# Reordering the opening of a fused attention and two-layer MLP kernel: group 0's main rows signalled first, pair 0's products ahead of pair 1's, a third term of group 1 summed by TensorE

## The chip, the cores and the metric

One core of a Trainium2 chip. The metric is the device time of one execution in microseconds (us); a kernel's time is the median of its runs.

## What is computed

x is (2, 4096, 192), weight_gen (2, 4096, 8, 7). All is float32, with 8192 tokens.

```python
w = exp(weight_gen - max) / (sum + 1e-9)          # softmax over the 7 taps
a[b, s, h*24 + g] = sum_k w[b, s, h, k] * x_pad[b, s + k, h*24 + g]   # 6 zero rows of padding
h = a.reshape(8192, 192) @ moe_w_in               # (192, 2048)
y = (relu(h) ** 2) @ moe_w_out                    # (2048, 192)
h2 = y @ moe2_w_in
out = (h2 * sigmoid(1.702 * h2)) @ moe2_w_out
```

## The kernel before

**Tiling.** The 8192 tokens are 16 groups of 512 (partition p holds 64 consecutive tokens, a group 4 of them). Each group goes through attention on VectorE (DVE), is turned so that features lie on partitions, and then through two layers (RELU2, GELU). A layer's 2048 hidden columns are 8 pairs of 2 chunks of 128. Every float32 value is split into a high part (fp32r) and the rest, its low part, and a product is made as high x high, high x low and low x high. The 192 features are 128 main rows and 64 rest rows. In a tile xin there are four planes: X_HI, X_LO (main rows, high and low), X_REST and X_TWIN (rest rows, high and low, in both halves of the partitions). TensorE (PE) works in half-array matmuls: one on partitions 0 to 63 (`low`), one on 64 to 127 (`high`), which run beside each other on different banks. Two such matmuls are called a slot in the prediction.

**Order of the work.** The lists of `opening` (L52), `a_round` (L65) and `closing` (L80) say for every engine in which order it takes the steps: "xT" (make the four planes of a group), "pair" (one pair of a layer), "fold"/"split" (turn the first layer's sum into the planes of the second), "out". PE is software-pipelined by two pairs: `both_products` (L817) makes the hidden products of pair s interleaved with the output products of pair b = s - 2: 18 hidden matmuls, 20 output ones. For a pair, ACT takes the hidden sum from PSUM (Relu, L482), makes the high part of its square (L487) and the square (L491), and DVE makes the low part g_lo (L612), which PE waits for after 9 of its 19 slots (L865); ten slots follow. PE may overwrite a hidden bank once ACT has taken pair s - 2 (`slot_free`).

**The opening.** PE waits for the identity, then `keep_warm(WARM)` (L899, L941) makes 22 matmuls of the identity, each two passes of float32 in the trace. DVE makes the softmax of group 0 and then its seven products window x probs (L683), from k = 6 down to 0, each into a tile of its own; they need the group's own rows of x (own_in), from k = 5 on the near halo rows (near_in), from k = 2 on the far ones (far_in). PE turns each product by 8 transposing passes that add up in the two banks of acc[RELU2] (`turn_term`, L886: part 0 the main rows, part 1 the rest), with one keep_warm matmul after each of the first six (`x_product_0`, L903), and signals x_product_done after the last. ACT copies X_HI (L506), X_TWIN (L507) and X_REST (L509); DVE makes X_LO (L621) and the low rest rows (L624). `lead_products` (L728) then makes the hidden products of pairs 0 and 1 side by side, each step for both pairs, and the crossed halves (low rows into chunk 1, high rows into chunk 0) last: first pair 0's, then pair 1's. `lead_done` holds PE until the earlier matmuls into the same bank are through.

**Weights.** Sixteen pieces (L224) go through four buffers of `work`: SP loads piece q, ACT makes its high part (`hi_piece`), DVE its low part (`lo_piece`), and SP waits for that before it loads piece q + 4 (L391). Dictionaries say behind which pair an engine does which piece: HI_AFTER, LO_BEFORE (L228 to L232). ACT does pieces 0 to 2 before xT (HI_BEFORE_X). PE waits for a piece's low part by `piece_split`.

**Group 1's attention.** 13 operations on DVE (7 products L303, 6 sums L316) are dealt out ahead of g_lo of pairs 0 to 6 (ATTENTION_1_BEFORE, L234); the last sum is left out, because PE adds the last two terms as it turns them (`x_product_1`, L914). That stands between pair 6's and pair 7's products, on PE's own time. The rest of the program (rounds 0 to 13 and the closing) has one round per group, and the change does not touch it, save that `attention` counts one step less for group 1.

**Loads.** SP issues in this order (L360 to L389): logits of group 0, near halos 0 and 1, piece 0, four far halos, piece 1 (three DMAs), logits of group 1, pieces 2 and 3, the window of group 1. ACT issues group 0's own rows, then near halos 2 and 3 (L537 to L540).

Of the kernel before, what the change touches and what calls it, by code (L numbers as in the profile page):

```python
# [32 lines left out]
WARM = 22  # L33
FILL = 3
# [61 lines left out]
def build(nc, x, weight_gen, w_ins, w_outs, out):  # L96
# [18 lines left out]
    with ExitStack() as ctx:  # L115
# [72 lines left out]
        x_product_done = sem("x_product_done")  # L188
        x_turned = sem("x_turned")
# [41 lines left out]
        LO_BEFORE = {1: (3,), 2: (4, 5), 4: (6,), 7: (7, 8), 8: (9,), 9: (10,), 10: (11,), 11: (12,)}  # L231
        LO_IN_ROUND = {0: (13,), 7: (14,), 8: (15,)}  # L232

        ATTENTION_1_BEFORE = {0: (0, 3), 1: (3, 4), 2: (4, 5), 3: (5, 7), 4: (7, 9), 5: (9, 11), 6: (11, 12)}  # L234
# [56 lines left out]
        STEPS = 2 * K - 2  # L291
        SHUFFLES = 16 * 24
        STORES = 16 * 24

        def attention(g, row0, part=(0, 2 * K - 1)):


            before = (g - 1) * STEPS
# [57 lines left out]
        def _(sp):  # L356
# [23 lines left out]
            load_piece(0)  # L380
            for p0, p1 in HALOS:
                load_far(sp, p0, p1)
            load_piece(1)
            sp.dma_start(probs[:, TG * LOGITS:2 * TG * LOGITS],
                         wg_dram[:, TG * LOGITS:2 * TG * LOGITS]).then_inc(logits_in[1], 16)
            for q in range(2, 4):
                load_piece(q)
# [23 lines left out]
            sp.wait_ge(attn_step, STEPS)  # L411
# [40 lines left out]
        def x_arrived(eng, s):  # L452
            if turned_by_pe(s):
                eng.wait_ge(x_product_done, s.g + 1)
            else:
                eng.wait_ge(raw_in, (s.g - 1) * SHUFFLES)

# [11 lines left out]
        def _(act):  # L469
# [30 lines left out]
            def do(s, opened=False):  # L500
                if s.what == "pair":
                    do_pair(s, opened)
                elif s.what == "xT":
                    x_arrived(act, s)
                    xt, (main, rest2) = xin[s.x], x_planes(s)
                    nc.scalar.activation(by_half(xt[:, X_HI, :]), main, ACT.Copy).then_inc(x1_hi, 1)  # L506
                    nc.scalar.activation(by_half(xt[HALF:P, X_TWIN, :]), rest2, ACT.Copy).then_inc(x1_twin, 1)  # L507
# [28 lines left out]
            act.sem_inc(out_ready, 1)  # L536
            act.dma_start(window[:, PAD:PAD + TG, :].rearrange("p t d -> p (t d)"),  # L537
                          x_dram[:, 0:TG * D]).then_inc(own_in, 16)
            for p0, p1 in HALOS[2:]:
                load_near(act, p0, p1)  # L540
# [3 lines left out]
            for s in opening():  # L544
                do(s, opened=True)
                if s.what == "xT" and s.g == 0:
                    hi_piece(3)
                    exps(1)
                if s.what == "pair":
                    for q in HI_AFTER.get(s.n, ()):  # L550
                        hi_piece(q)
# [22 lines left out]
        def _(dve):  # L574
# [40 lines left out]
            def do(s, opened=False):  # L615
                if s.what == "pair":
                    do_pair(s, opened)
                elif s.what == "xT":
                    xt, (main, rest2) = xin[s.x], x_planes(s)
                    dve.wait_ge(x1_twin if opened else x1_hi, s.g + 1)  # L620
# [63 lines left out]
            for q in range(2):  # L684
                lo_piece(q)
            for s in opening():
                if s.what == "pair":
                    for q in LO_BEFORE.get(s.n, ()):
                        lo_piece(q)
                    if s.n == 0:  # L690
                        softmax_start(1)
                        lo_piece(2)
                        quotients(1)
# [29 lines left out]
        def _(pe):  # L723
# [4 lines left out]
            def lead_products(both):  # L728
# [13 lines left out]
                def lead(s, m):  # L742
                    half(s, low, 0, m, start=m == 0)
                    half(s, high, 1, m, start=m == 0)

                pe.wait_ge(x1_hi, 1)
                lead(both[0], 0)
                piece_split(pe, 0)
                lead(both[0], 1)
# [240 lines left out]
```

## Time and profile before

| | |
|---|---|
| median of 3 runs | 1132.44 us (1131.97 to 1133.02) |
| the profiled execution | 1132.9 us, its span 1130.9 us |
| PE busy | 1123.8 us (99%) |
| DVE busy | 719.4 us (64%) |
| ACT busy | 665.2 us (59%) |
| chain that ended last | PE 99%, DVE 1% |

The span runs from the first instruction to the last, and all times in views count from its start. PE is the matmul engine; SP only issues DMAs here. Matmuls of a group in the timeline are merged ("x8"), so that a group's length holds the end of its last matmul, which lies beside the next group's start. The profile numbers an instruction by its line; Here these are the numbers of the kernel before.

### The profile page before, as it was taken

How to read it: one execution, taken by the hardware profiler on the slowest of the kernel's cores; microseconds unless marked ns; L12 is line 12 of the kernel's file. 1: busy time of each engine (PE TensorE's matmuls, PEld its weight loads, DVE VectorE, ACT ScalarE, POOL GpSimd, SP SyncE). 2: the span in 40 equal slices, each digit the busy share in tenths (PEclk: the TensorE clock that was granted, in tenths of full speed). 3: DMA queues.
4: the chain of work that ended last, by engine and by line, in shares of the span. 5: the costliest groups of instructions: out<-in, count | busy, mean ns of one | idle time of the engine just before them, and what ended most of it. 6: DMA issues, size and time to landing. Idle time of an engine off the chain costs nothing.

```text
span 1130.9 us, 25341 instructions
## 1 busy us (share of the span) xinstructions
PE 1123.8 (99%) x9854; PEld 930.4 (82%) x9854; DVE 719.4 (64%) x869; ACT 665.2 (59%) x705; POOL 3.1 (0%) x9
## 2 busy tenths in 40 slices
PE   8999999999999999999999999999999999999998
PEld 7888888888888888888888888888888888888887
DVE  7887584755848567584775847658475684845432
ACT  5875665546565565655556565565665656655544
POOL 1000000000000000000000000000000000000000
PEclk9999999999999999999999999999999999999999
DMA  6520101001010100101001010010101101000001
GB/s 173 150 89 12 44 9 49 14 14 45 7 46 14 49 14 6 43 14 49 14 9 43 10 49 14 12 44 7 48 14 28 32 6 44 14 14 15 1 4 26
DMA packets 78687, 36.46 MB, mean 32 GB/s; under 512 B 58060, under 2 KB 75468, under 8 KB 78536
## 3 DMA queue, kind: packets, MB, share of 16 engines
q1 hardware_dynamic: 78282, 35.41, 11.9%
q10 hardware_dynamic: 382, 0.74, 0.2%
q8 instruction: 15, 0.25, 0.1%
q14 instruction: 8, 0.07, 0.0%
HBM read 24.30 MB, written 6.29 MB: 27 GB/s over the span
## 4 chain that ended last, share of the span: by engine, by line
PE 99%; DVE 1%; ACT 0%; issue 0%; POOL 0%; POOLq 0%
PE hidden L827 41%; PE acc L846 20%; PE acc L838 20%; PE acc L842 10%; PE hidden L831 5%; PE hidden L901 1%; PE acc L894 1%; DVE term L284 0%; DVE g_lo L612 0%; PE acc L782 0%; DVE attn L284 0%; PE acc L785 0%; PE acc L791 0%; PE acc L790 0%; PE acc L789 0%
## 5 line engine op out<-in xcount | busy, mean ns | idle before, releaser
L827 PE MATMUL hidden<-xin,win 64*128 64x512 f32 x4064 | 698.3, 386 | 0.2 <-ACT first L482 0.2
L838 PE MATMUL acc<-g_hi,wout 64*128 64x512 f32 x2032 | 541.5, 386 | 0.0
L827 PEld LDWEIGHTS hidden<-xin,win 64*128 64x128 f32 x4064 | 472.6, 184 | 80.3 <-ACT first L482 0.6
L612 DVE TENSOR_TENSOR g_lo<-gate,g_hi 128x1024 fp32r<-128x1024 f32 x256 | 313.5, 1225 | 232.7 <-ACT g_hi L498 226.5
L838 PEld LDWEIGHTS acc<-g_hi,wout 64*128 64x128 f32 x2032 | 373.8, 184 | 39.8 <-issue 0.2
L842 PE MATMUL acc<-g_lo,wout 64*128 64x512 f32 x1016 | 311.4, 386 | 1.2 <-DVE g_lo L612 1.2
L846 PE MATMUL acc<-g_lo,wout 64*128 64x512 f32 x1016 | 311.4, 386 | 0.0
L846 PE MATMUL acc<-g_hi,wout 64*128 64x512 f32 x1016 | 311.3, 386 | 0.0
L482 ACT ACTIVATE first<-hidden 128x1024 f32<-128x1024 f32 x128 | 131.5, 1027 | 201.4 <-PE hidden L827 200.3
L494 ACT ACTIVATE gate<-hidden 128x1024 f32<-128x1024 f32 x128 | 131.2, 1025 | 194.4 <-PE hidden L827 193.3
L842 PEld LDWEIGHTS acc<-g_lo,wout 64*128 64x128 f32 x1016 | 186.9, 184 | 21.6 <-DVE g_lo L612 1.7
L846 PEld LDWEIGHTS acc<-g_hi,wout 64*128 64x128 f32 x1016 | 186.9, 184 | 19.9
L846 PEld LDWEIGHTS acc<-g_lo,wout 64*128 64x128 f32 x1016 | 186.9, 184 | 19.8
L610 DVE CAST g_hi<-gate 128x1024 fp32r<-128x1024 f32 x122 | 84.5, 693 | 127.2 <-ACT gate L491 127.2
L491 ACT ACTIVATE gate<-first 128x1024 f32<-128x1024 f32 x128 | 135.9, 1062 | 6.0
L498 ACT ACTIVATE g_hi<-gate 128x1024 fp32r<-128x1024 f32 x128 | 135.9, 1062 | 4.1
L831 PE MATMUL hidden<-xin,tail 64*128 64x512 f32 x508 | 99.0, 386 | 0.0
L284 DVE TENSOR_TENSOR term<-window,probs 128x768 f32<-128x768 f32 x92 | 87.6, 954 | 3.9
L316 DVE TENSOR_TENSOR attn<-attn,term 128x768 f32<-128x768 f32 x89 | 84.7, 952 | 0.0
L831 PEld LDWEIGHTS hidden<-xin,tail 64*128 64x128 f32 x508 | 47.6, 184 | 10.0
L506 ACT ACTIVATE xin<-raw 128x512 fp32r<-128x512 f32 x14 | 8.9, 632 | 34.8 <-DMA raw<-term 34.8
L621 DVE TENSOR_TENSOR xin<-raw,xin 128x512 fp32r<-128x512 f32 x14 | 9.7, 692 | 26.5 <-ACT xin L506 26.5
(83 smaller groups left out, 360.2 us busy)
## 6 DMA issues: line engine op xcount, KB each, us to landing
window<-x SPq DMA_DIRECT2D x14, 960.0 KB, 4.8
out<-work SPq DMA_DIRECT2D x360, 16.0 KB, 1.4
raw<-term SPq DMA_DIRECT2D x336, 16.0 KB, 1.8
work<-moe_w_out SPq DMA_DIRECT2D x8, 384.0 KB, 3.5
work<-moe_w_in SPq DMA_DIRECT2D x4, 512.0 KB, 5.8
probs<-weight_gen SPq DMA_DIRECT2D x1, 1568.0 KB, 9.5
work<-moe_w_in SPq DMA_DIRECT2D x4, 256.0 KB, 4.5
work<-moe_w_in SPq DMA_DIRECT2D x8, 128.0 KB, 4.9
```

What stands on the lines that cost most here:

```text
L284: return eng.tensor_tensor(dst.rearrange("p t (h g) -> p t h g", h=H), xs, w.to_broadcast([P, t1 - t0, H, G]), ALU.mult)
L316: last = nc.vector.tensor_tensor(total, total, term[:, k % 2, :, :], ALU.add)
L482: nc.scalar.activation(first[:, s.k, :], hidden_of(s), ACT.Relu).then_inc(hidden_taken, 1)
L491: nc.scalar.activation(gate[:, s.k, :], first[:, s.k, :], ACT.Square).then_inc(squared, 1)
L494: nc.scalar.activation(gate[:, s.k, :], hidden_of(s), ACT.Gelu_apprx_sigmoid).then_inc(hidden_taken, 1)
L498: nc.scalar.activation(g_hi[:, s.k, :], gate[:, s.k, :], ACT.Copy).then_inc(hi_done[GELU], 1)
L612: nc.vector.tensor_tensor(g_lo[:, s.k, :], gate[:, s.k, :], g_hi[:, s.k, :], ALU.subtract).then_inc(g_ready, 1)
L827: return nc.tensor.matmul(hidden[:, s.k, chunk, :], w[rows, wi, odd if place else even], xt[rows, xi, :], start=start, stop=stop)
L831: return nc.tensor.matmul(hidden[:, s.k, chunk, :], last_lo[rows, s.j, :], xt[rows, xi, :], start=False, stop=False)
L838: return nc.tensor.matmul(acc[b.acc][:, 0, :], wo[rows, 2 * b.j + c, wcols], g_hi[rows, b.k, c * N:(c + 1) * N], start=start, stop=False)
L842: return nc.tensor.matmul(acc[b.acc][:, 0, :], wo[rows, 2 * b.j + c, 0:P], g_lo[rows, b.k, c * N:(c + 1) * N], start=False, stop=stop)
L846: return nc.tensor.matmul(acc[b.acc][:, 1, :], wo[rows, 2 * b.j + c, P:2 * P], g[rows, b.k, c * N:(c + 1) * N], start=start, stop=stop)
```

## The change

Seven edits, all in the opening:

1. WARM is 17 instead of 22, FILL 1 instead of 3, and the keep_warm(1) between the terms of group 0 goes.
2. `turn_term` signals x_main_done after the main rows of the last term and x_product_done after the rest rows. ACT's X_HI waits for the first, its X_TWIN for the second; DVE's X_LO waits for X_HI alone (x1_hi) instead of the twin.
3. `lead_products` finishes pair 0 first, with three steps of pair 1 between where pair 0 would wait; pair 1's other steps follow.
4. DVE: the low part of piece 1 moves from ahead of xT to behind it, that of piece 3 from ahead of pair 1 to ahead of pair 0 (behind piece 2), the quotients of group 1 from ahead of pair 0 to ahead of pair 1.
5. Group 1's attention is dealt out anew: none ahead of pair 0, and one sum less. PE turns three terms instead of two.
6. ACT: exps(1) moves from before pair 0 to behind it, and its two near halo loads ahead of group 0's own rows.
7. SP: piece 0 goes behind the far halos, piece 2 ahead of group 1's logits.

```diff
@@ -30,8 +30,8 @@
 PAIRS = 8
 FIRST_N = 12
 BY_SQUARE = 6
-WARM = 22
-FILL = 3
+WARM = 17
+FILL = 1
 QUAD = 32
 ATTENTION_AT = {1: (0, 2), 2: (2, 4), 3: (4, 6), 4: (6, 9), 5: (9, 12), 6: (12, 13)}
 TURN_AT = 6
@@ -186,6 +186,7 @@
         attn_ready = sem("attn_ready")
         sum_step = sem("sum_step")
         x_product_done = sem("x_product_done")
+        x_main_done = sem("x_main_done")
         x_turned = sem("x_turned")
         raw_in = sem("raw_in")
         hidden_done = sem("hidden_done")
@@ -228,10 +229,10 @@
         HI_BEFORE_X = (0, 1, 2)
         HI_AFTER = {0: (4,), 1: (5,), 2: (6,), 4: (7,), 5: (8,), 6: (9,), 7: (10,), 8: (11,), 9: (12,), 10: (13,)}
         HI_IN_ROUND = {0: (14,), 2: (15,)}
-        LO_BEFORE = {1: (3,), 2: (4, 5), 4: (6,), 7: (7, 8), 8: (9,), 9: (10,), 10: (11,), 11: (12,)}
+        LO_BEFORE = {2: (4, 5), 4: (6,), 7: (7, 8), 8: (9,), 9: (10,), 10: (11,), 11: (12,)}
         LO_IN_ROUND = {0: (13,), 7: (14,), 8: (15,)}
 
-        ATTENTION_1_BEFORE = {0: (0, 3), 1: (3, 4), 2: (4, 5), 3: (5, 7), 4: (7, 9), 5: (9, 11), 6: (11, 12)}
+        ATTENTION_1_BEFORE = {1: (0, 2), 2: (2, 3), 3: (3, 6), 4: (6, 8), 5: (8, 11)}
 
         def piece_split(eng, q):
 
@@ -289,13 +290,14 @@
                    attn[:, :, :].rearrange("p t d -> p (t d)")]
 
         STEPS = 2 * K - 2
+        STEPS_1 = STEPS - 1
         SHUFFLES = 16 * 24
         STORES = 16 * 24
 
         def attention(g, row0, part=(0, 2 * K - 1)):
 
 
-            before = (g - 1) * STEPS
+            before = (g - 1) * STEPS - (0 if isinstance(g, int) and g == 1 else STEPS - STEPS_1)
             total = attn[:, :, :]
 
             def mul(k):
@@ -377,14 +379,13 @@
                 for c in range(2):
                     sp.dma_start(swapped[:, :, c, :], src[:, :, 1 - c, :]).then_inc(piece_in[q % 4], 16)
 
-            load_piece(0)
             for p0, p1 in HALOS:
                 load_far(sp, p0, p1)
-            load_piece(1)
+            for q in range(3):
+                load_piece(q)
             sp.dma_start(probs[:, TG * LOGITS:2 * TG * LOGITS],
                          wg_dram[:, TG * LOGITS:2 * TG * LOGITS]).then_inc(logits_in[1], 16)
-            for q in range(2, 4):
-                load_piece(q)
+            load_piece(3)
             sp.dma_start(window[:, PAD + TG:, :].rearrange("p t d -> p (t d)"),
                          x_dram[:, TG * D:2 * TG * D]).then_inc(window_in, 16)
             for q in range(4, 16):
@@ -408,7 +409,7 @@
                         sp.dma_start(raw[row:row + QUAD, a // 4, P * q:P * q + P], src).then_inc(raw_in, 16)
 
             FIRST = (2 * TG - PAD) * D
-            sp.wait_ge(attn_step, STEPS)
+            sp.wait_ge(attn_step, STEPS_1)
             load_window(slice(FIRST, FIRST + (TG + PAD) * D))
             with sp.Fori(0, ROUNDS - 1) as i:
                 shuffle(i + 2)
@@ -451,7 +452,7 @@
 
         def x_arrived(eng, s):
             if turned_by_pe(s):
-                eng.wait_ge(x_product_done, s.g + 1)
+                eng.wait_ge(x_main_done, s.g + 1)
             else:
                 eng.wait_ge(raw_in, (s.g - 1) * SHUFFLES)
 
@@ -504,6 +505,8 @@
                     x_arrived(act, s)
                     xt, (main, rest2) = xin[s.x], x_planes(s)
                     nc.scalar.activation(by_half(xt[:, X_HI, :]), main, ACT.Copy).then_inc(x1_hi, 1)
+                    if turned_by_pe(s):
+                        act.wait_ge(x_product_done, s.g + 1)
                     nc.scalar.activation(by_half(xt[HALF:P, X_TWIN, :]), rest2, ACT.Copy).then_inc(x1_twin, 1)
                     act.wait_ge(x1_twin, s.g + 1)
                     nc.scalar.activation(xt[0:HALF, X_REST, :], xt[HALF:P, X_TWIN, :],
@@ -534,10 +537,10 @@
 
             act.sem_inc(out_summed, 1)
             act.sem_inc(out_ready, 1)
+            for p0, p1 in HALOS[2:]:
+                load_near(act, p0, p1)
             act.dma_start(window[:, PAD:PAD + TG, :].rearrange("p t d -> p (t d)"),
                           x_dram[:, 0:TG * D]).then_inc(own_in, 16)
-            for p0, p1 in HALOS[2:]:
-                load_near(act, p0, p1)
             exps(0)
             for q in HI_BEFORE_X:
                 hi_piece(q)
@@ -545,8 +548,9 @@
                 do(s, opened=True)
                 if s.what == "xT" and s.g == 0:
                     hi_piece(3)
-                    exps(1)
                 if s.what == "pair":
+                    if s.n == 0:
+                        exps(1)
                     for q in HI_AFTER.get(s.n, ()):
                         hi_piece(q)
 
@@ -617,7 +621,7 @@
                     do_pair(s, opened)
                 elif s.what == "xT":
                     xt, (main, rest2) = xin[s.x], x_planes(s)
-                    dve.wait_ge(x1_twin if opened else x1_hi, s.g + 1)
+                    dve.wait_ge(x1_hi, s.g + 1)
                     nc.vector.tensor_tensor(by_half(xt[:, X_LO, :]), main, by_half(xt[:, X_HI, :]),
                                             ALU.subtract).then_inc(x1_lo, 1)
                     dve.wait_ge(x1_twin, s.g + 1)
@@ -681,15 +685,17 @@
                     dve.wait_ge(far_in, 16 * 4)
                 to = TERMS_0[k].rearrange("p (t d) -> p t d", t=TG)
                 attention_mul(nc.vector, 0, k, to, 0, 0, TG).then_inc(term_done, 1)
-            for q in range(2):
-                lo_piece(q)
+            lo_piece(0)
             for s in opening():
                 if s.what == "pair":
                     for q in LO_BEFORE.get(s.n, ()):
                         lo_piece(q)
                     if s.n == 0:
+                        lo_piece(1)
                         softmax_start(1)
                         lo_piece(2)
+                        lo_piece(3)
+                    if s.n == 1:
                         quotients(1)
                     if s.n in ATTENTION_1_BEFORE:
                         a, b = ATTENTION_1_BEFORE[s.n]
@@ -739,36 +745,47 @@
                     return nc.tensor.matmul(hidden[:, s.k, chunk, :], win[s.layer][rows, wi, cols], xt[rows, xi, :],
                                             start=start, stop=stop)
 
-                def lead(s, m):
+                def straight(s, m):
                     half(s, low, 0, m, start=m == 0)
-                    half(s, high, 1, m, start=m == 0)
-
+                    return half(s, high, 1, m, start=m == 0)
+
+                def crossed(s, m, stop=False):
+                    half(s, low, 1, m, stop=stop)
+                    return half(s, high, 0, m, stop=stop)
+
+                def tails(s, stop=False):
+                    nc.tensor.matmul(hidden[:, s.k, 0, :], tail[s.layer][low, s.j, :], xt[low, X_REST, :],
+                                     start=False, stop=stop)
+                    return nc.tensor.matmul(hidden[:, s.k, 1, :], tail[s.layer][high, s.j, :], xt[high, X_TWIN, :],
+                                            start=False, stop=stop)
+
+                one, two = both
                 pe.wait_ge(x1_hi, 1)
-                lead(both[0], 0)
+                straight(one, 0)
                 piece_split(pe, 0)
-                lead(both[0], 1)
-                for m in range(2):
-                    lead(both[1], m)
+                straight(one, 1)
+                straight(two, 0)
                 pe.wait_ge(x1_lo, 1)
-                for s in both:
-                    lead(s, 2)
+                straight(one, 2).then_inc(lead_done, 1)
+                straight(two, 1)
+                pe.wait_ge(lead_done, 1)
+                for m in range(3):
+                    crossed(one, m)
                 pe.wait_ge(x1_ready, 1)
                 pe.wait_ge(x1_rest, 1)
                 pe.wait_ge(piece_hi, 2)
-                for s in both:
-                    lead(s, 3)
+                crossed(one, 3).then_inc(lead_done, 1)
+                straight(two, 2)
+                pe.wait_ge(lead_done, 2)
+                straight(one, 3)
                 piece_split(pe, 1)
-                for s in both:
-                    nc.tensor.matmul(hidden[:, s.k, 0, :], tail[s.layer][low, s.j, :], xt[low, X_REST, :],
-                                     start=False, stop=False)
-                    nc.tensor.matmul(hidden[:, s.k, 1, :], tail[s.layer][high, s.j, :], xt[high, X_TWIN, :],
-                                     start=False, stop=False).then_inc(lead_done, 1)
-                for s in both:
-                    pe.wait_ge(lead_done, s.n + 1)
-                    for m in range(4):
-                        half(s, low, 1, m, stop=m == 3)
-                        last = half(s, high, 0, m, stop=m == 3)
-                    last.then_inc(hidden_done, 1)
+                tails(one, stop=True).then_inc(hidden_done, 1)
+                straight(two, 3)
+                tails(two).then_inc(lead_done, 1)
+                pe.wait_ge(lead_done, 3)
+                for m in range(4):
+                    last = crossed(two, m, stop=m == 3)
+                last.then_inc(hidden_done, 1)
 
             def output_product(s):
 
@@ -893,7 +910,8 @@
                         cols = slice(t * D + HALF * part, t * D + HALF * part + P)
                         last = nc.tensor.matmul(at, flat[:, cols], ident[:], is_transpose=True,
                                                 start=first_term and t == 0, stop=last_term and t == TG - 1)
-                return last
+                    if last_term:
+                        last.then_inc(x_product_done if part else x_main_done, 1)
 
             def keep_warm(count):
 
@@ -905,20 +923,16 @@
 
                 for m, k in enumerate(reversed(range(K))):
                     pe.wait_ge(term_done, m + 1)
-                    last = turn_term(TERMS_0[k], m == 0, m == K - 1)
-                    if m < K - 1:
-                        keep_warm(1)
-                last.then_inc(x_product_done, 1)
+                    turn_term(TERMS_0[k], m == 0, m == K - 1)
                 keep_warm(FILL)
 
             def x_product_1():
 
 
-                sources = (term[:, (K - 1) % 2, :, :], attn[:, :, :])
+                sources = (term[:, (K - 2) % 2, :, :], attn[:, :, :], term[:, (K - 1) % 2, :, :])
                 for m, src in enumerate(sources):
-                    pe.wait_ge(attn_step, STEPS - 1 + m)
-                    last = turn_term(src, m == 0, m == 1)
-                last.then_inc(x_product_done, 1)
+                    pe.wait_ge(attn_step, STEPS_1 - 2 + m)
+                    turn_term(src, m == 0, m == 2)
 
             def run(steps, behind, opened=False):
 
```

## Rows read from the trace of the kernel before

**Rows 1.** The page: an engine's busy time; a group: busy us, mean ns | idle before.
```profile
PE 1123.8 (99%) x9854; PEld 930.4 (82%) x9854; DVE 719.4 (64%) x869; ACT 665.2 (59%) x705; POOL 3.1 (0%) x9
...
L621 DVE TENSOR_TENSOR xin<-raw,xin 128x512 fp32r<-128x512 f32 x14 | 9.7, 692 | 26.5 <-ACT xin L506 26.5
```

**Rows 2.** Busy time by stretch: stretch, its length, then busy us of each engine.
```profile
25.00:30.00 5.00, 3.75 (x34) 2.96 (x32) 4.66 (x6) 4.97 (x6) 0.00 (x0) 1.00 0.20 50
30.00:35.00 5.00, 5.00 (x47) 4.35 (x46) 4.91 (x8) 4.94 (x6) 0.00 (x0) 1.00 0.71 212
```

**Rows 3.** Chain that ended last, in order of time: start us, length us, work.
```profile
26.54 0.73 PE acc L842 x2
...
33.42 0.91 PE hidden L827 x8
...
37.73 0.91 PE hidden L827 x8
...
46.34 1.90 PE acc L894 x16
```

**Rows 4.** Timeline of PE, 0 to 22 us: start us, length us, group.
```profile
1.54 7.81 PE L901 MATMUL hidden<-ident 128*128 128x128 f32 x44 [1.54 <-POOL ident L430]
9.19 1.04 PE L894 MATMUL acc<-ident,attn 128*128 128x128 f32 x8
10.06 0.39 PE L901 MATMUL hidden<-ident 128*128 128x128 f32 x2
...
15.77 1.04 PE L894 MATMUL acc<-ident,first 128*128 128x128 f32 x8
...
17.49 2.80 PE L739 MATMUL hidden<-xin,win 64*128 64x512 f32 x16
...
20.60 1.65 PE L739 MATMUL hidden<-xin,win 64*128 64x512 f32 x12
```

**Rows 5.** Busy time by stretch of 1 us; (x) counts the instructions that lie in it.
```profile
6.00:7.00 1.00, 1.00 (x6) 1.00 (x6) 0.90 (x4) 0.00 (x0) 0.00 (x0) 1.00 0.99 338
7.00:8.00 1.00, 1.00 (x11) 1.00 (x10) 1.00 (x2) 0.00 (x0) 0.00 (x0) 1.00 1.13 260
```

**Rows 6.** Timeline of DVE, 0 to 30 us.
```profile
6.97 0.96 DVE L284 TENSOR_TENSOR attn<-window,probs 128x768 f32<-128x768 f32 x1
...
11.32 1.82 DVE L284 TENSOR_TENSOR first<-window,probs 128x768 f32<-128x768 f32 x2
...
21.20 0.38 DVE L590 TENSOR_REDUCE sums_of<-probs 128x32 f32<-128x224 f32 x1
...
22.65 0.96 DVE L284 TENSOR_TENSOR attn<-window,probs 128x768 f32<-128x768 f32 x1
...
25.27 1.22 DVE L612 TENSOR_TENSOR g_lo<-gate,g_hi 128x1024 fp32r<-128x1024 f32 x1
```

**Rows 7.** Timeline of ACT, 10 to 30 us.
```profile
12.91 0.84 ACT L258 ACTIVATE wout<-work 128x768 fp32r<-128x768 f32 x1 [0.22 <-DMA work<-moe_w_out]
16.84 0.60 ACT L506 ACTIVATE xin<-acc 128x512 fp32r<-128x512 f32 x1 [3.09 <-PE acc L894]
...
21.83 1.03 ACT L482 ACTIVATE first<-hidden 128x1024 f32<-128x1024 f32 x1 [1.05 <-PE hidden L739]
...
23.85 1.04 ACT L491 ACTIVATE gate<-first 128x1024 f32<-128x1024 f32 x1
...
25.75 1.00 ACT L482 ACTIVATE first<-hidden 128x1024 f32<-128x1024 f32 x1
```

**Rows 8.** Timeline of ACT's queue, 0 to 3 us: its loads' issues.
```profile
0.89 0.39 ACTq L537 DMA_DIRECT2D window<-x  x1
1.31 1.16 ACTq L345 DMA_DIRECT2D window<-x  x2
```

**Rows 9.** DMA issues of 0 to 60 us: KB each, median us to landing.
```profile
window<-x ACTq DMA_DIRECT2D x1, 384.0 KB, 4.3
window<-x SPq DMA_DIRECT2D x1, 384.0 KB, 6.9
```

## The prediction

> **What bounds the kernel now.** I read the page first: PE is busy 1123.8 of 1130.9 us, so almost nothing is idle, and no other engine comes near [rows 1]. Then busy time by stretch, to find the 7 us that are left: PE has 3.75 us of work in 25 to 30 us, and all 5.00 in 30 to 35 [rows 2]. From there on the chain that ended last is PE alone, with one pair's products (38 half-array matmuls, which run two abreast, so 19 slots) from 33.42 to 37.73, 4.31 us, 0.227 us a slot [rows 3]. So whatever reaches this steady state earlier moves the end by as much, and whatever adds PE work behind it costs its full length. The change lies wholly in these first 50 us. The rest are timelines of PE, DVE, ACT and the DMA issues [rows 4 to 9].
>
> **PE's warm-up and the turning of group 0.** From 9.19 to 15.77 us are six turned terms of 8 passes and six fillers of 2: 60 passes in 6.58 us, 0.110 each, so 0.88 a term and 0.22 a filler [rows 4]. WARM 22 to 17 takes out ten passes at the end of the 44. What does one of these cost? 44 passes last from 1.54 to 9.19, 0.174 each, and by stretch 6 lie in the seventh us and 11 in the eighth [rows 4, 5]: passes run at half pace up to about 7 us and at 0.110 after. (The clock column says 1.00 in both, though the pace is that of the two levels, 1.2 and 2.4 GHz.) The ten that go are of the fast kind: **-1.10 us**. The six fillers between terms: **-1.32 us**. FILL 3 to 1 lies under ACT's first copy, which PE waits for anyway: nothing; one filler is 0.22 us, and the copy takes 0.60. PE's first term would then start at 8.09; DVE has it at 7.93 (6.97 + 0.96) and the seventh at 13.14 (11.32 + 1.82) [rows 6], against a start of the seventh term at 8.09 + 6 x 0.88 = 13.37. So DVE stays ahead, by 0.16 and 0.23 us; with that gone, each later product would move PE one for one.
>
> **Main rows signalled first.** ACT copies X_HI at 16.84, 1.07 after the last term's start [rows 4, 7]; with the signal four passes earlier it comes 0.44 sooner: **-0.44 us**, X_HI at 13.37 + 1.07 - 0.44 = 14.00. ACT must be free: piece 2 ends at 13.75 [rows 7], and is now issued ahead of group 1's logits, so I take it as no later. ACT's new wait (x_product_done, before the twin) is met 0.44 us later, under its own copy of 0.60. PE's products of pair 0 start 0.65 after X_HI [rows 4, 7], at 14.65 instead of 17.49. X_LO now waits for X_HI alone: it ends at 14.65 + 0.69, the rest at 16.05 [rows 1].
>
> **Pair 0 ahead of pair 1.** Before, pair 0's last four slots start at 20.60 and ACT takes it at 21.83, that is 0.32 after their 0.91 us: 4.34 us after PE's start [rows 4, 7]. After, pair 0 is complete in 12 slots (nine of its own and three of pair 1 that fill the waits): 12 x 0.227 = 2.72, and 0.32. Its waits: X_LO comes after three slots, 0.69 against 0.68; the rest rows are there at +1.40, needed at +1.82; piece 1's low part, which DVE now makes after xT, ends at 16.05 + 0.68 = 16.73, needed at +2.5 = 17.15. I add 0.05. ACT takes pair 0 at 14.65 + 3.09 = 17.74: **-1.25 us** in this part. The new lead_done wait in the middle has other slots behind the matmuls it waits for.
>
> **DVE's order.** ACT's gate for pair 0 ends at 24.89, but DVE starts g_lo at 25.27, since products of group 1's attention stand ahead of it [rows 6, 7]. Afterwards these come behind pair 0. What stands ahead then, from 16.73, is the softmax start (two operations of 224 elements, 0.38 each), piece 2 low (0.69 and about 0.4) and piece 3 low (1.22, as g_lo of the same size) [rows 1, 6]: it ends by 19.8, against a gate at 20.8: **-0.35 us**. PE's g_lo stall ends at 22.05 instead of 26.54 [rows 3]. Behind it the pairs must keep PE's pace. Pair 1: ACT goes from pair 0 to pair 1 in 3.92 us [rows 7], now with exps(1), 0.39, between: gate at 24.95. DVE has g_lo(0) to 22.0, the quotients 1.45 (21.20 to 22.65), two products 1.8 [rows 6]: g_lo(1) from 25.2 to 26.4. PE asks for it 10 + 9 slots after 22.05, at 26.36. This is met with no cushion at all; by the same walk pair 2 has 0.7 us.
>
> **One more term by PE.** DVE loses one addition of 0.95 us, which is off the path. PE turns three terms for group 1 where two took 1.90 us, 46.34 to 48.24, in the saturated stretch [rows 3]: 8 more passes cost 0.88 by pace and 0.95 by share. I take **+0.95 us**. Its cover is none: PE has no idle time to hide it in.
>
> **Loads.** ACT issues two halo loads (1.16 us) ahead of its own window rows: these are issued at 2.05 instead of 0.89 and must land by 6.97 [rows 6, 8]. Nearest is its own landing time, 4.3 us: 6.35, no cost [rows 9]. The farthest of the same size took 6.9 in fuller queues: 8.95, 1.98 late, of which 0.16 is PE's cushion: bounds 0 and +1.8. I take 0, as fewer bytes are issued ahead of it than of that one. A gain is excluded: DVE waited for the softmax, not for this. On SP, piece 0 goes behind the four far halos, issued by 4.1; even with 6.9 it lands at 11.0, and ACT, with three copies of about 1 us, is done by 14.0. Group 1's logits go behind piece 2: issued by 7.5, with 6.9 they are there at 14.4, needed at 16.7. Reading main rows on ACT while PE still writes the others, and DVE and ACT reading the two banks together, shows in no row: 0 as for the separate tiles of the rest of the kernel, 0.6 if they excluded each other (one copy).
>
> **The sum.** -1.10 - 1.32 - 0.44 - 1.25 - 0.35 + 0.95 = -3.51 us. The profiled execution has 1132.9 around its span of 1130.9, so 1129.4; it stood 0.46 above the median of the runs shown, 1132.44, and the forecast for the median is **1128.9 us**.
>
> **Rival 1, the loads set the start.** For: the DMA engines are full in the stretches where the terms begin (share 0.99 and 1.13 [rows 5]), and DVE waits for all of group 0's rows. Against: halo and window bytes are ahead of every weight now. Own rows late by 1 us give +0.84, 1129.7; the worst row gives 1130.7.
>
> **Rival 2, a wait of pair 1 in place of pair 0's.** Its g_lo has no cushion. Quotients, products and exps in this order cost up to the 0.6 us by which one more DVE operation would be late: 1129.5.
>
> **Rival 3, the clock (slower).** The fillers go, and between 8 and 14 us PE has only transposes. Before, they stood with a filler in each 1.10 us and ran at full pace, 0.110 a pass, and so did group 1's inside dense work; no row has a stretch of transposes alone. If the clock falls to half there, the price is 0.88 a term and 2.72 for the 12 slots behind. If only the slots are slow: -0.8, 1131.7, no change that can be told. If four terms are too: +6.2, 1135.1. It decides the sign from +3.5 on: the 12 slots and one term. For: no other matmul is left between 8.1 and 14.2 us. Against: PE's 1.25 us without work in 25 to 30 did not bring the pace down behind it [rows 2, 3]. The Trainium skill (TensorE: Matmul & The Clock Gate, Part 4: PE-mode transpose) says that a transpose doesn't count as PE activity in the way a matmul does. By that rule this rival would be the likely one; the trace neither bears it out nor refutes it, since a filler stands in every term.
>
> **How the numbers follow.** Forecast 0.60. Rival 2 0.10 (1129.5). Rival 1 0.12: 0.07 below and 0.05 above the border. Rival 3 0.16: 0.07 no change, 0.09 slower. 0.02 for no gain at all, if ACT never starts sooner because a piece of weights holds it. A measurement of this kernel can tell 0.2%, 2.26 us, from no change: faster is below 1130.2. So faster 0.77, same 0.14, slower 0.09. Range: low end 1127.7, which is the sum with 0.88 for the term, 0.6 more from the two terms with the longest walk (pair 0 first, DVE's order), and the 0.5 us by which the runs shown lie from their median; the upper end 1131.6 takes in rivals 1 and 2 and most of the short case of rival 3.
>
> **What would show it.** PE timeline: 34 passes from 1.54, first term at 8.1, eight passes a term without gaps, first products at 14.65. ACT: X_HI at 14.0, pair 0's Relu at 17.7 (21.83 before), then pair 4's 4.5 us sooner. Chain: 24 passes for group 1, 2.85 us. Wrong if the first product on DVE starts after 7.1 (rival 1), if PE idles before g_lo(1) at 26 (rival 2), or if transposes take 0.22 us a pass (rival 3).

## The result and the profile after

The changed kernel takes 1130.23 us (median of 15 runs, 1129.75 to 1131.88) against 1132.35 (15 runs, 1131.69 to 1133.07): 2.1 us less, ratio 0.9983 with a 95% interval of 0.9975 to 0.9991. Measured again, it was 1129.97 against 1132.56, 2.6 us less, 0.9979 (0.9970 to 0.9988). So it is faster, but by less than the forecast 3.5: 1130.23 and 1129.97 lie on either side of the 1130.2 that I had called the border. The profiled execution took 1129.9 us.

The page: 2.9 us less span, and PE's wait for g_lo 0.7 us (1.2 on the page of before, there L842).

```profile
span 1128.0 us, 25304 instructions
...
PE 1120.9 (99%) x9836; PEld 926.8 (82%) x9836; DVE 718.2 (64%) x868; ACT 665.3 (59%) x705; POOL 3.1 (0%) x9
...
L859 PE MATMUL acc<-g_lo,wout 64*128 64x512 f32 x1016 | 311.4, 386 | 0.7 <-DVE g_lo L616 0.7
```

DVE in order of time; the first two rows answer to [rows 6], and the last is g_lo of pair 0.

```profile
7.26 0.96 DVE L285 TENSOR_TENSOR attn<-window,probs 128x768 f32<-128x768 f32 x1 [0.88 <-DMA window<-x]
...
11.61 1.82 DVE L285 TENSOR_TENSOR first<-window,probs 128x768 f32<-128x768 f32 x2
...
14.95 0.69 DVE L625 TENSOR_TENSOR xin<-acc,xin 128x512 fp32r<-128x512 f32 x1 [0.38 <-ACT xin L507]
...
18.67 1.22 DVE L277 TENSOR_TENSOR win<-work,win 128x1024 fp32r<-128x1024 f32 x1
21.38 1.23 DVE L616 TENSOR_TENSOR g_lo<-gate,g_hi 128x1024 fp32r<-128x1024 f32 x1 [1.49 <-ACT gate L492]
```

The first product starts at 7.26, not at 6.97, and the bracket says why: a wait of 0.88 us for the window's DMA. The logits were there earlier (DVE's first operation starts at 3.69, before: 4.25), so the softmax would have let it start at 6.4. DVE is free from 19.9 on, and g_lo starts right behind the gate.

ACT in order of time, against [rows 7]:

```profile
10.97 1.06 ACT L259 ACTIVATE win<-work 128x1024 fp32r<-128x1024 f32 x1 [6.04 <-DMA work<-moe_w_in]
12.64 1.06 ACT L259 ACTIVATE win<-work 128x1024 fp32r<-128x1024 f32 x1 [0.61 <-DMA work<-moe_w_in]
13.61 0.82 ACT L259 ACTIVATE wout<-work 128x768 fp32r<-128x768 f32 x1
14.34 0.58 ACT L507 ACTIVATE xin<-acc 128x512 fp32r<-128x512 f32 x1
...
18.28 1.03 ACT L483 ACTIVATE first<-hidden 128x1024 f32<-128x1024 f32 x1 [0.99 <-PE hidden L759]
...
20.30 1.04 ACT L492 ACTIVATE gate<-first 128x1024 f32<-128x1024 f32 x1
...
22.48 1.00 ACT L483 ACTIVATE first<-hidden 128x1024 f32<-128x1024 f32 x1
```

Pieces 0 and 1 land later (before: 8.97 and 11.63), so that the three copies run up to 14.34 and X_HI follows without a gap: it waits for its own queue, not for PE. Pair 0's Relu is at 18.28 instead of 21.83.

PE in order of time, against [rows 4]:

```profile
1.54 6.06 PE L919 MATMUL hidden<-ident 128*128 128x128 f32 x34 [1.54 <-POOL ident L431]
8.27 1.09 PE L911 MATMUL acc<-ident,attn 128*128 128x128 f32 x8 [0.67 <-DVE attn L285]
...
12.69 1.91 PE L911 MATMUL acc<-ident,first 128*128 128x128 f32 x16
...
14.97 3.04 PE L745 MATMUL hidden<-xin,win 64*128 64x512 f32 x22
```

34 passes instead of 44; the first term at 8.27 waits for DVE, and terms follow each other in 0.87 us. The last row is the new order of pairs 0 and 1. What PE waited for between 15 and 30 us (engine, line, what it waited for, total, times, longest):

```profile
PEld acc L859 <- DVE g_lo L616: 1.1, 1, 1.1
...
PE acc L859 <- DVE g_lo L616: 0.7, 1, 0.7
PEld hidden L745 <- PE hidden L745: 0.5, 2, 0.3
PEld hidden L745 <- PE hidden L759: 0.5, 1, 0.5
```

Rows with PE hidden on both sides are PE waiting for its own matmuls, at lead_done. Then the chain that ended last, against [rows 3]:

```profile
29.59 0.91 PE hidden L844 x8
...
33.90 0.91 PE hidden L844 x8
...
42.51 2.77 PE acc L911 x24
```

33.90 answers to 37.73: 3.83 us sooner in the steady state. The turning of group 1 is now 24 passes in 2.77 us instead of 16 in 1.90: 0.87 is given back, and 2.96 are left. Busy time by stretch, against [rows 2] (PE's is the first number behind the stretch's length): PE is full from 25 us on, and the loss left is in 20 to 25.

```profile
20.00:25.00 5.00, 4.35 (x38) 3.25 (x36) 3.48 (x7) 4.97 (x7) 0.00 (x0) 1.00 0.55 160
25.00:30.00 5.00, 5.00 (x48) 4.08 (x46) 5.00 (x7) 4.97 (x7) 0.00 (x0) 1.00 0.26 53
```

### The profile page after: what moved, and what is told of

The parts are those of the page before. It is cut to its first block, busy times and chain, and to the rows that moved or that the text cites. A ratio compares the mean times of both kernels' runs of the same rounds, so it can differ in the third digit from the quotient of the medians.

```text
span 1128.0 us, 25304 instructions
## 1 busy us (share of the span) xinstructions
PE 1120.9 (99%) x9836; PEld 926.8 (82%) x9836; DVE 718.2 (64%) x868; ACT 665.3 (59%) x705; POOL 3.1 (0%) x9
## 4 chain that ended last, share of the span: by engine, by line
PE 98%; DMA 1%; ACT 0%; SPq 0%; DVE 0%; issue 0%
PE hidden L844 41%; PE acc L863 20%; PE acc L855 20%; PE acc L859 10%; PE hidden L848 5%; DMA work<-moe_w_in 1%; PE hidden L745 0%; PE acc L911 0%; SPq L352 0%; DVE g_lo L616 0%; PE acc L799 0%; ACT win L259 0%; ACT g_hi L488 0%; ACT first L483 0%; ACT gate L492 0%; PE acc L802 0%
```

## The experiments

Times are medians, and each ratio is against the kernel before, run in the same series. Its medians lie between 1132.26 and 1132.56 us, so a difference between runs of two series is known to about 0.3 us only. The first series (before: 1132.56 us) undoes one edit each.

**The changed kernel again.** No edit.

> The changed kernel itself, as the base for the others on this chip. Its profile had a span 2.9 us below the kernel before, its median is 2.1 us below. Theory (loads): group 0's own rows and the first weight pieces land late and by a varying amount, which the single profile shows at its mildest; then the looks differ in the start of DVE's first product (7.26 us there) and of ACT's X_HI (14.34). Rival (steady): every look has these at the same times within 0.1 us, and the 0.8 us between profile and median lies elsewhere. Both expect 0.998 of the kernel before, 1129.8 to 1130.4 us.

1129.97 us (11 runs, 1129.61 to 1131.20). The profile has DVE's first product at 7.37 and X_HI at 14.39, within 0.11 and 0.05 us of the first one; the profiles below that keep ACT's new load order go up to 7.83.

**Loads as before.**

```diff
-for p0, p1 in HALOS[2:]:
-    load_near(act, p0, p1)
 act.dma_start(window[:, PAD:PAD + TG, :]...)
+for p0, p1 in HALOS[2:]:
+    load_near(act, p0, p1)
...
+load_piece(0)
 for p0, p1 in HALOS:
     load_far(sp, p0, p1)
-for q in range(3):
-    load_piece(q)
+load_piece(1)
 sp.dma_start(probs[...])
-load_piece(3)
+for q in range(2, 4):
+    load_piece(q)
```

> The changed kernel with the loads of the kernel before, on ACT and on SP. Theory (loads): DVE's first product at 6.6 to 7.0 us, ACT's piece 1 at 11.6 instead of 12.64, X_HI at 14.0, and the time at least 0.3 us below the changed kernel's (1129.9 or less); if the varying landings are the 0.8 us between profile and median, 1129.3 or less. Rival (the new order of the loads helps or does nothing): the same time or slower, since the logits land 0.5 us later again.

1129.49 us (9 runs, 1129.01 to 1130.89), 0.48 below the changed kernel, ratios 0.9975 (0.9965 to 0.9985) and 0.9979, so their intervals overlap. The time is what the theory said, the way to it is not: X_HI was expected at 14.0, with piece 1 at 11.6. DVE starts at 6.51, but then waits 0.68 us for the far rows:

```profile
6.51 0.96 DVE L285 TENSOR_TENSOR attn<-window,probs 128x768 f32<-128x768 f32 x1
...
10.75 0.96 DVE L285 TENSOR_TENSOR gate<-window,probs 128x768 f32<-128x768 f32 x1 [0.68 <-DMA window<-x]
```

And ACT:

```profile
12.64 1.06 ACT L259 ACTIVATE win<-work 128x1024 fp32r<-128x1024 f32 x1 [2.52 <-DMA work<-moe_w_in]
...
14.42 0.58 ACT L508 ACTIVATE xin<-acc 128x512 fp32r<-128x512 f32 x1
```

X_HI is where it was: 14.42, against 14.34 and 14.39 in the changed kernel's two profiles. Both orders of the loads bring the start to the same point by different waits: the last term starts at 13.57 here and in the changed kernel's first profile. Piece 1 comes at 12.64 with the old loads too, so the edit to the loads is not shown to be what made it late.

**Two terms instead of three.**

```diff
-STEPS_1 = STEPS - 1
+STEPS_1 = STEPS
-ATTENTION_1_BEFORE = {..., 5: (8, 11)}
+ATTENTION_1_BEFORE = {..., 5: (8, 11), 6: (11, 12)}
-sources = (term[:, (K - 2) % 2, :, :], attn[:, :, :], term[:, (K - 1) % 2, :, :])
+sources = (term[:, (K - 1) % 2, :, :], attn[:, :, :])
```

> The changed kernel with DVE making the last but one sum of group 1 again (ahead of pair 6's g_lo) and PE turning two terms. Theory: PE's third term is paid in full, so 0.87 us less than the changed kernel, about 1129.3; 16 passes in 1.9 us at 42.5. Rival (DVE is the bound there): the sum makes g_lo of pair 6 or the turning late, and nothing is gained; then PE shows a gap before its transposes at 42.5 or behind pair 7.

1128.96 us (6 runs, 1128.76 to 1129.27): 1.0 less, and each of the six lies below all eleven of the changed kernel. In the chain:

```profile
42.80 1.90 PE acc L911 x16
```

No gap stands ahead of it; DVE had room for the sum. The edit to PE's term was a plain loss.

**Pairs 0 and 1 side by side as before** (the old `lead_products`).

> The changed kernel with the products of pairs 0 and 1 side by side as before. Theory: pair 0's Relu 1.0 to 1.25 us later than 18.28 and the whole time by as much, about 1131.3. Rival (ACT's pace of 3.7 us a pair hides it, since PE waits for ACT and not for its own products): Relu later, but the steady state from pair 4 reached within 0.3 us of the changed kernel.

1131.25 us (11 runs): 1.3 more. ACT's X_HI and pair 0's Relu:

```profile
14.73 0.60 ACT L507 ACTIVATE xin<-acc 128x512 fp32r<-128x512 f32 x1
...
19.35 1.03 ACT L483 ACTIVATE first<-hidden 128x1024 f32<-128x1024 f32 x1 [1.66 <-PE hidden L745]
```

They are 4.62 us apart, where the changed kernel has 3.94: 0.68 more. The other 0.39 of the 1.07 us to 18.28 is X_HI, since own rows landed late in this profile (DVE's first product at 7.78). The steady state came 1.0 us later (34.92), so ACT's pace hides nothing. The 0.68 are not the order alone: PE's old order reaches the tails of both pairs early and now waits there for piece 1's low part, which DVE makes after xT by edit 4 (engine, line, what it waited for, total, times, longest).

```profile
PEld hidden L768 <- DVE tail L269: 0.4, 1, 0.4
```

At 0.227 us a slot, and 0.33 for the first, the tails would have started at 17.30 instead of 17.55, and the slot behind the wait takes 0.34. So I estimate that up to 0.35 of the 0.68 come from the two edits' meeting.

The second series (before: 1132.35 us).

**Warm-up and fillers as before.**

```diff
-WARM = 17
-FILL = 1
+WARM = 22
+FILL = 3
...
     turn_term(TERMS_0[k], m == 0, m == K - 1)
+    if m < K - 1:
+        keep_warm(1)
```

> The changed kernel with WARM 22, FILL 3 and the keep_warm(1) between the terms of group 0, as before. Theory: PE's turning sets the start again, last term at about 15.8 instead of 13.6 to 13.7 us, X_HI at 16.4 instead of 14.4: 2.0 us more than the changed kernel, about 1132.0; pair 0's Relu at 20.3. Rival (the loads hide it): only 1 us more, since ACT and DVE are late by the loads in any case.

1131.88 us (11 runs, 1131.01 to 1133.72), ratio 0.9997 (0.9988 to 1.0006): the gain is gone, as far as can be told. X_HI as expected, now behind a wait for PE:

```profile
16.47 0.60 ACT L507 ACTIVATE xin<-acc 128x512 fp32r<-128x512 f32 x1 [1.77 <-PE acc L911]
```

The profile shows two things more. PE's last term starts at 15.84, so X_HI follows it by 0.63 us, where the kernel before has 1.07: this is the early signal of the main rows, at its full 0.44. And PE starts pair 0's products 1.00 us behind X_HI, where the changed kernel has 0.63, since the three fillers last longer than ACT's copy:

```profile
16.71 0.83 PE L919 MATMUL hidden<-ident 128*128 128x128 f32 x6
17.47 3.00 PE L745 MATMUL hidden<-xin,win 64*128 64x512 f32 x22
```

So with the early signal FILL 3 to 1 is worth 0.37 us; I had put it at nothing.

**DVE's and ACT's order as before.**

```diff
-LO_BEFORE = {2: (4, 5), ...}
+LO_BEFORE = {1: (3,), 2: (4, 5), ...}
-ATTENTION_1_BEFORE = {1: (0, 2), 2: (2, 3), 3: (3, 6), 4: (6, 8), 5: (8, 11)}
+ATTENTION_1_BEFORE = {0: (0, 3), 1: (3, 4), 2: (4, 5), 3: (5, 7), 4: (7, 9), 5: (9, 11)}
```

Besides, piece 1's low part is ahead of xT, piece 3's ahead of pair 1, and exps(1) and quotients(1) are ahead of pair 0.

> The changed kernel with the order of DVE's and ACT's opening as before: pieces 0 and 1 low ahead of xT, exps(1), the quotients and three products of group 1 ahead of pair 0's g_lo, piece 3 low ahead of pair 1. Theory: with pair 0 complete at 18.3, g_lo of pair 0 then waits for DVE: 16.4 plus softmax start 0.7, piece 2 low 0.95, quotients 1.45, three products 2.65 is about 22.3 instead of 21.4, so 0.9 us more than the changed kernel, about 1130.9. Rival (my forecast's term): 0.35 us.

1130.98 us (11 runs): 1.0 more than the changed kernel's 1129.97, 0.8 more than its 1130.23. DVE:

```profile
20.00 0.96 DVE L285 TENSOR_TENSOR attn<-window,probs 128x768 f32<-128x768 f32 x1
20.88 1.82 DVE L285 TENSOR_TENSOR term<-window,probs 128x768 f32<-128x768 f32 x2
22.62 1.22 DVE L615 TENSOR_TENSOR g_lo<-gate,g_hi 128x1024 fp32r<-128x1024 f32 x1
```

g_lo stands behind the three products though ACT's gate ended at 21.85: 0.77 us. DVE's order held g_lo back by 0.38 us in the kernel before and holds it back by twice that once pair 0 comes sooner. Its X_LO is late as well (15.46, 0.88 behind X_HI, against 0.61), because piece 1's low part stands ahead of it.

**Own rows first on ACT, piece 2 behind xT, two terms.**

```diff
+act.dma_start(window[:, PAD:PAD + TG, :]...)
 for p0, p1 in HALOS[2:]:
     load_near(act, p0, p1)
-act.dma_start(window[:, PAD:PAD + TG, :]...)
-HI_BEFORE_X = (0, 1, 2)
+HI_BEFORE_X = (0, 1)
 if s.what == "xT" and s.g == 0:
+    hi_piece(2)
     hi_piece(3)
```

and the edit to two terms.

> The changed kernel with three edits: ACT issues group 0's own rows ahead of its halo rows again (SP's order stays new), piece 2's high part moves behind xT on ACT, and PE turns two terms of group 1 instead of three. Theory: DVE's first product at 6.4 to 6.6 and the seventh done at 12.6, PE's first term at 7.0 to 8.1 by the end of its warm-up, X_HI at 13.3 to 14.0, set by PE or by piece 1 instead of by own rows and three pieces: 0.4 to 1.0 us less from the loads and 0.87 from the term, 1128.1 to 1128.7. Rival (the DMA engines' total sets it: whatever is loaded first makes another thing late): X_HI at 14.4 as in every order so far, and 1129.1.

1128.50 us (6 runs, 1128.18 to 1128.68), 0.9966 (0.9953 to 0.9978). DVE's first product at 6.57, X_HI at 14.03, set by PE, whose first term follows the warm-up at 8.15.

**The same with WARM 12.**

> The same with WARM 12. Theory: PE's warm-up ends by 6.8 at the latest, its first term is then set by DVE alone; 0 to 0.5 us less than with 17, where the first term waits until 8.1, and nothing where it doesn't. Rival (clock): the pace rises later or not at all in transposes alone; then passes of 0.22 us behind 7 us and X_HI after 15, 1 to 5 us more.

1128.19 us (5 runs, 1128.14 to 1128.32), 0.9964 (0.9951 to 0.9978): 4.2 us below the kernel before, the best version here. PE:

```profile
1.53 5.49 PE L920 MATMUL hidden<-ident 128*128 128x128 f32 x24 [1.53 <-POOL ident L431]
7.67 1.09 PE L912 MATMUL acc<-ident,attn 128*128 128x128 f32 x8 [0.65 <-DVE attn L285]
...
12.09 1.91 PE L912 MATMUL acc<-ident,first 128*128 128x128 f32 x16
```

X_HI at 13.60. PE was idle for 0.65 us ahead of the first term, and the terms run at full pace, 0.87 us each.

The third series (before: 1132.26 us).

**The changed kernel with WARM 4.**

> The changed kernel with WARM 4: eight passes, over by about 3.3 us, then nothing on PE until the first term at 7.3 to 8.7 us, and only transposes up to 14. Theory 1 (transposes count for the clock as matmuls do): PE begins them at half pace and comes to full pace before they end; a few terms take 1.75 us instead of 0.87, X_HI about 1 to 3 us later than 14.4, and the products behind run at full pace. Theory 2 (the rule of rival 3: they don't count): all seven terms at 1.75 us, X_HI at 20 or later, and the first products at half pace too, 0.45 us a slot; 6 to 9 us more than the changed kernel.

1132.37 us (10 runs), 2.4 more than the changed kernel. PE:

```profile
1.54 2.08 PE L919 MATMUL hidden<-ident 128*128 128x128 f32 x8 [1.54 <-POOL ident L431]
8.52 1.97 PE L911 MATMUL acc<-ident,attn 128*128 128x128 f32 x8 [4.91 <-DVE attn L285]
10.28 3.06 PE L911 MATMUL acc<-ident,term 128*128 128x128 f32 x16
13.18 1.91 PE L911 MATMUL acc<-ident,gate 128*128 128x128 f32 x16
14.93 1.91 PE L911 MATMUL acc<-ident,first 128*128 128x128 f32 x16
...
17.09 3.05 PE L745 MATMUL hidden<-xin,win 64*128 64x512 f32 x22
```

The first eight passes behind the pause take 1.76 us, 0.22 each; in the next sixteen the pace changes, and from 13.18 on a term takes 0.87. PE does nothing but transposes from 8.52 to 16.67. So transposes alone brought the pace up: theory 1 holds, and the 6 to 9 us of theory 2 did not come. It is the pace that tells this; the clock column of the profile reads 1.00 at either pace.

**The kernel before with the warm-up and filler edit alone.** The diff is the reverse of the one above, on the kernel before.

> The kernel before with WARM 17, FILL 1 and no keep_warm between the terms, and nothing else. My forecast's two terms say 2.4 us less. Theory (loads): DVE's products start at 6.5 to 7.0 and wait once for the far rows, ACT's three pieces end at 13.8 to 14.5; the last term starts at 13.4 to 13.6 and X_HI is at 14.5 to 14.7 instead of 16.84, and g_lo of pair 0 moves by the same: 2.1 to 2.3 us less, 1130.1 to 1130.3. Rival (DVE's order then sets g_lo): under 1.5 us less.

1130.34 us (11 runs, 1129.96 to 1130.55), 0.9981 (0.9972 to 0.9990): 1.9 us less, as much as all seven edits of the change within the intervals, and less than the 2.1 to 2.3 expected. ACT, then DVE:

```profile
12.66 1.07 ACT L258 ACTIVATE win<-work 128x1024 fp32r<-128x1024 f32 x1 [3.11 <-DMA work<-moe_w_in]
13.65 0.84 ACT L258 ACTIVATE wout<-work 128x768 fp32r<-128x768 f32 x1
14.40 0.58 ACT L506 ACTIVATE xin<-acc 128x512 fp32r<-128x512 f32 x1
```

```profile
6.44 0.96 DVE L284 TENSOR_TENSOR attn<-window,probs 128x768 f32<-128x768 f32 x1
...
22.80 1.22 DVE L612 TENSOR_TENSOR g_lo<-gate,g_hi 128x1024 fp32r<-128x1024 f32 x1
```

X_HI is 2.44 us earlier than at 16.84, held by pieces 1 and 2, and g_lo 2.47 us earlier than at 25.27.

The fourth series (before: 1132.32 us) takes two of the combined run's three edits one at a time, on the changed kernel: first own rows ahead on ACT's queue, then piece 2's high part behind xT.

> The changed kernel with one edit: ACT issues group 0's own rows first again. Theory: DVE's first product at 6.4 to 6.6 instead of 7.3 to 7.8, seventh done by 12.6, X_HI then at ACT's three pieces (13.6 to 14.4) or PE's warm-up (14.0): 0.2 to 0.6 us less than the changed kernel. Rival: piece 1 lands at 12.6 and holds X_HI at 14.4, nothing gained.

1130.29 us (11 runs, 1129.36 to 1131.35). DVE's first product is at 6.74, X_HI at 14.10, 0.24 earlier than in the changed kernel's profile; the median shows no gain.

> The changed kernel with one edit: ACT makes the high part of piece 2 behind xT instead of ahead. Theory: own rows late (first product at 7.3 to 7.8) still set the last term at 13.6 to 14.0, so X_HI at 14.2 to 14.6: 0 to 0.2 us less. Together with the run that has own rows first this says which of the two holds the start; if each alone gains nothing and both together gained 0.4 us, they hold it together.

1130.02 us (11 runs). DVE's first product is at 7.83, X_HI at 14.78, behind a wait of 0.92 for PE: late own rows set it. No gain either. That own rows and the three pieces hold the start together is what the combined run's X_HI suggests, and no more: its gain over two terms alone is 0.25 us by the two series (3.85 against 3.60 below the kernel before), within their intervals.

## Why the prediction was too large

**Size.** The range held, the side was right, and 2.1 to 2.6 us stand for 3.5. Two things make the difference. First, 0.55 us by the profiles: 2.96 in place of 3.51. Of this, X_HI is 0.34 (loads), pair 0 is 0.20, and the third term gives 0.08 back; the rest is small terms. Second, profiles and medians: the two profiled executions lie 3.04 us apart, the medians 2.12. The one before was 0.55 above its median and the one after 0.37 below. I had written that the first stood above and still took the whole sum off the median; a sum built on one execution is no better known than the spread of executions, here 1.4 us before and 2.1 after. One cause can be read from the profiles, though no run shows it for the kernel before: 34 warm-up passes took between 5.46 and 6.88 us, and in the kernel before the first term follows the warm-up without a gap, so such a spread would move its end one for one.

**Warm-up and fillers (-2.42).** Right: alone on the old kernel the edit brings the steady state from 37.73 to 35.29, 2.44 us, and 1.9 in the median. Taken back, it costs 1.7 to 1.9, with 0.37 in the profile from the fillers behind the last term, a term that the sum had at nothing. I named the cushions of 0.16 and 0.23 us on DVE and then let nothing use them up.

**Loads (0, bound +1.8).** This step failed. X_HI was at 14.34 instead of 14.00, +0.34, because ACT was not free: I had read the landings off one execution and taken its three copies as done by 14.0, and piece 1 came at 12.64 instead of 11.63. Own rows, issued 1.14 us later, came late as well and made DVE wait 0.88; without ACT's delay X_HI would have been at 14.20.

How much of this the new order of the loads causes is only in part shown. In eight profiles with ACT's new order DVE's first product started between 7.26 and 7.83, and it always waited for the window; in six with the old it started between 6.44 and 6.97 and never did. So own rows came late by the edit, rival 1 in small. Piece 1, though, came at 12.64 and 12.66 in the two other profiles with the old loads (loads as before, warm-up edit alone), so its 11.63 in the kernel before was an early one. And loads as before gave no clear gain in the median. The sum had no term for what both orders share: the DMA engines' busy share is 0.77 to 1.18 from 2 to 14 us in either. That this makes each order bring another transfer late is my reading; no run separates it.

**Main rows first (-0.44).** Right where ACT waits for PE: X_HI follows the last term's start by 0.63 us instead of 1.07 in the run with the old fillers. In the changed kernel's profile ACT could not use it in full, since its queue was busy until 14.34; the signal would have allowed about 14.20. No run takes this edit back.

**Pair 0 first (-1.25).** From X_HI to the Relu it is 3.94 us instead of 4.99, so 1.05 less. In the run with the old order 0.68 of it goes, up to 0.35 of which is that run's wait for piece 1's low part; the other 0.37 is there in that run too, and I put it down to DVE's X_LO waiting for X_HI alone, which no run takes back by itself. The 0.2 us missing are the lead_done waits: 3.31 us from PE's start to the Relu instead of 3.09, though I had written that other slots cover them. The slot behind each of the two waits takes 0.33 us instead of 0.23; one slot is too short a cover. Undone, the order costs 1.0 to 1.3 us in the median.

**DVE's order (-0.35).** The term is right by itself (g_lo 0.04 us behind the gate), but the edits are not a sum: undone in the changed kernel it costs 0.8 to 1.0, because both the gate and DVE must be early. The profile with the old order was also hit by the late landing told under Open, so this price is rough. Rival 2 did not come: g_lo of pair 1 ran from 25.71 to 26.93 with PE asking at 27.14, and PE shows no wait there. The cushion is 0.2 us.

**Third term (+0.95).** 0.87 by the chain, 1.0 by the run with two terms. Right, and the only edit that a run shows to be a loss. The warm-up edit alone has its steady state (fourth pair's products) at 35.29, all seven edits at 33.90: 1.39 us for the other six, of which the term gives 0.87 back. The 0.5 us that are left by the profiles are too few to show in the medians, which is why the warm-up edit alone is as fast as all seven.

**The clock (rival 3).** It did not come. Transposes alone kept the pace at 0.110 us a pass in every run, and in the run with WARM 4 they brought it up from 0.22. The Trainium skill's sentence in TensorE: Matmul & The Clock Gate (Part 4), that a transpose doesn't count as PE activity in the same way, does not hold for these float32 transposes. (In rival 3 two bases stand side by side: -0.8 is counted from the kernel before, +6.2 from the forecast. 1131.7 and 1135.1 are both right by its terms.)

**Open.** Why single executions of the changed kernel reach 1131.9 us. Late own rows explain a spread of about 0.6 us by the profiles, not 2.1. A part may lie behind the opening, where I had not looked: in the profiles of the old fillers and of DVE's old order, ACT waits 4.5 and 4.4 us for a later group's turned rows to land (2.6 to 3.6 in the other twelve), PE is idle 0.2 us shortly after, and the distance from the end of group 1's turning to the end of the span is 0.6 us longer than in the kernel before. These two are the only profiles with a gap of PE between 50 and 1100 us, and both lie above their medians, by 0.9 and 0.5 us.

```profile
118.29 0.63 ACT L507 ACTIVATE xin<-raw 128x512 fp32r<-128x512 f32 x1 [4.49 <-DMA raw<-term]
121.38 1.20 PE L844 MATMUL hidden<-xin,win 64*128 64x512 f32 x8 [0.22 <-ACT gate L495]
```

No profile of the changed kernel itself shows it. The combined version spreads by 0.5 us and that with WARM 12 by 0.2, in few runs.

## What to carry to other kernels

An opening is a race of several queues to one point, so ask for each of them (DMA, ACT, DVE, PE) when it would arrive if the others were early; gains of one stop at the next, here X_HI gained 0.3 us in the combined run before PE's warm-up held it. Work moved onto the engine that is full all the time is paid in full, however neatly it shortens another engine's list. Check a bundle of edits against its largest single one: here a shorter warm-up and eight fillers fewer did as much as the whole.

## What was not expected of the hardware

The start of the full pace varies between executions: 34 warm-up passes lasted from 5.46 to 6.88 us in ten profiles. By the passes in each microsecond, the pace rose soon after 4 us in one execution (9 passes from 4 to 5) and only after 7 in another (9 from 7 to 8). PE idle for 1.39 us between warm-up and first term (the changed kernel's profile at 1129.96 us) did not bring the pace down. In the run with WARM 4, whose eight passes were over at 3.6 and were followed by 4.91 us of pause, the passes began at 0.22; the pace had not yet risen before that pause (7 passes from 2 to 3 us), so this run does not show that a pause brings it down.
